# Windowed-attention scores from 64x64 tiles of TensorE, and q, k and output turns ahead of the probability turns

### Which function is being tuned?

```python
# q, k, v: (4 batches, 8 heads, 576 positions, 64), fp32; the score stage is what the change touches
scores = q @ k.T / 8
rel = pos[:, None] - pos[None, :]
mask = (rel >= 0) & (rel < 128)                 # causal, a window of 128 keys
scores = where(mask, scores - slope[h] * rel, -1e9)
attn = softmax(scores)
x = (attn @ v) as (2304, 512)
x = soft_moe(x, phi, w1, w2)                    # 8 experts with 4 slots each, softmax over tokens and over slots
h = x @ w_in
out = (h * clip(h + 3, 0, 6) / 6) @ w_out       # 512 -> 2048 -> 512
```

### What was edited?

`scores` splits the 128 queries into two halves of 64. The first half is multiplied by keys 0 to 191 of the 256 (those of the tile before, then its own), the second by keys 64 to 255; the 64 keys outside the window of the half are not computed. Each half is a tile of 64 columns of TensorE, so the four matmuls of a pair of heads use four 64x64 tiles. k in SBUF is laid out with its ring of three tiles innermost, so 192 keys are one run; where the ring wraps (`n % KRING == 0`) they are two runs of 128 and 64. In a period, `turn_probs(m - 1)` stands behind the turns of q, k and outputs (and the matmuls of the slot sums) instead of ahead of them. `fill_unused` writes once, at the start, the columns that no matmul of scores writes any more and that `merge` reads; it takes the place of matmuls at the start that only occupied the engine.

```diff
-    k_t = place("k_t", [P, KRING, PAIRS, P], early + 12288)
+    k_t = place("k_t", [P, PAIRS, KRING, P], early + 12288)
...
-                parts = ([(0, P, n - 1)] if n % TILES else []) + [(P, R, n)]
                 for i in range(2):
                     a = 2 * half + i
-                    for c0, keys, nk in parts:
-                        for j in range(2):
-                            side = j * HD
-                            o = i * 2 * P + c0
-                            ins = pe.matmul(ps_s[m % 2][0:R, j, o:o + keys], q_t[side:side + HD, n % 2, a, 0:R],
-                                            k_t[side:side + HD, nk % KRING, a, 0:keys], start=True, stop=True)
+                    for rows, c0, c1 in ((0, 0, P + HD), (HD, HD, 2 * P)):
+                        if rows >= R:
+                            continue
+                        if n % TILES == 0:
+                            runs = [(P, c1, n)]
+                        elif n % KRING:
+                            runs = [(c0, c1, n - 1)]
+                        else:
+                            runs = [(c0, P, n - 1), (P, c1, n)]
+                        for first, last, nk in runs:
+                            key = first - (P if nk == n else 0)
+                            for j in range(2):
+                                side, o = j * HD, i * 2 * P
+                                ins = pe.matmul(ps_s[m % 2][rows:rows + HD, j, o + first:o + last],
+                                                q_t[side:side + HD, n % 2, a, rows:rows + HD],
+                                                k_t[side:side + HD, a, :, :].rearrange("p r c -> p (r c)")
+                                                [:, nk % KRING * P + key:nk % KRING * P + key + last - first],
+                                                start=True, stop=True)
                 ins.then_inc(scored, 1)
...
+            def fill_unused(i):
+
+                for j in range(2):
+                    whole = ps_s[i][:, j, :]
+                    pe.matmul(whole[:, P + HD:3 * P - HD], ident[:, :], ident[:, :], start=True, stop=True)
+                    pe.matmul(whole.rearrange("p (x y) -> p x y", y=HD)[:, 0:8:7, :], ident[:, :],
+                              ident[:, :].rearrange("p (x y) -> p x y", y=HD), start=True, stop=True)
+
             pe.wait_ge(ident_ready, 1)
-            occupy(5, bank[5])
+            fill_unused(0)
...
-            occupy(1, bank[5])
             for m in range(UNITS - 1):
                 if m == 0:
                     scores(0)
                     turn_half(k_in, ps_b, 1, k_ld[0], k_turned)
-                    occupy(2, bank[5])
+                    fill_unused(1)
                     scores(1)
...
-                if m >= 1:
-                    turn_probs(m - 1)
                 if batch_at(m, CMAX_AT) is not None:
...
                 if output_in(m) is not None:
                     turn_o(output_in(m))
                     route(output_in(m))
+                if m >= 1:
+                    turn_probs(m - 1)
                 if m >= 2:
                     attend(m - 2)
```

More of the change, by code:

```diff
@@ L503, in turn_k @@
                 R = rows_of(n)
-                act.activation(k_t[:, n % KRING, :, 0:R], ps_b[:, :].rearrange("p (a m) -> p a m", m=P)[:, :, 0:R],
+                act.activation(k_t[:, :, n % KRING, 0:R], ps_b[:, :].rearrange("p (a m) -> p a m", m=P)[:, :, 0:R],
                                ACT.Copy).then_inc(k_copied, 1)
@@ L544, in _ @@
             act.wait_ge(k_turned, 1)
-            act.activation(k_t[:, 0, 2:4, :], ps_b[:, CHUNK:2 * CHUNK].rearrange("p (a m) -> p a m", m=P),
+            act.activation(k_t[:, 2:4, 0, :], ps_b[:, CHUNK:2 * CHUNK].rearrange("p (a m) -> p a m", m=P),
                            ACT.Copy).then_inc(k_copied, 1)
@@ L661, in _ @@
             dve.wait_ge(k_half_turned, 1)
-            dve.tensor_copy(k_t[:, 0, 0:2, :], ps_b[:, 0:CHUNK].rearrange("p (a m) -> p a m", m=P))\
+            dve.tensor_copy(k_t[:, 0:2, 0, :], ps_b[:, 0:CHUNK].rearrange("p (a m) -> p a m", m=P))\
                .then_inc(k_half_copied, 1)
@@ L763, in _ @@
                     dve.wait_ge(k_turned, 2)
-                    dve.tensor_copy(k_t[:, 1, :, :], ps_b[:, :].rearrange("p (a m) -> p a m", m=P))\
+                    dve.tensor_copy(k_t[:, :, 1, :], ps_b[:, :].rearrange("p (a m) -> p a m", m=P))\
                        .then_inc(k_copied, 1)
```

### What does the profiler show before the change?

The page is one execution under the profiler, slowest core; times in us unless marked ns, Lnnn a source line. Parts: engine busy times, 40 slices in busy tenths (PEclk is TensorE's granted clock), DMA queues, the critical chain, the costliest instruction groups (busy, mean ns, idle before and its releaser), DMA issues.

```text
span 419.4 us, 9756 instructions
## 1 busy us (share of the span) xinstructions
PE 410.2 (98%) x3472; PEld 333.6 (80%) x3472; DVE 243.5 (58%) x716; ACT 213.8 (51%) x610; POOL 48.4 (12%) x97
## 2 busy tenths in 40 slices
PE   8799999999999999999999999999999999999996
PEld 7688888888888876537688888888888888888885
DVE  4568888778778786305686444444444444353532
ACT  4878878777677731004585343433434343434341
POOL 2333133233213310200000000000000000000000
PEclk9999999999999999999999999999999999999999
DMA  9968989899699798999701000010101000010101
GB/s 176 256 187 247 260 248 236 250 235 274 178 234 263 243 335 314 390 386 396 290 2 51 0 31 21 0 50 0 50 0 50 0 21 29 0 50 0 50 0 52
DMA packets 76164, 61.37 MB, mean 146 GB/s; under 512 B 57952, under 2 KB 57952, under 8 KB 76128
## 3 DMA queue, kind: packets, MB, share of 16 engines
q1 hardware_dynamic: 74032, 60.37, 48.1%
q10 hardware_dynamic: 2096, 0.52, 0.7%
HBM read 56.16 MB, written 4.72 MB: 145 GB/s over the span
## 4 chain that ended last, share of the span: by engine, by line
PE 93%; ACT 4%; issue 1%; DVE 1%; POOL 0%; POOLq 0%
PE probs_turned L1277 23%; PE out_turned L1277 22%; PE scores L997 7%; PE probs_turned L1006 5%; PE scores L1263 4%; PE out_turned L1022 4%; PE routes L1050 4%; PE out_turned L1026 3%; PE scores L1172 3%; PE scores L1197 3%; ACT probs L526 3%; PE turns L1037 2%; PE turns L959 2%; PE probs_turned L1317 1%; PE routes L976 1%
## 5 line engine op out<-in xcount | busy, mean ns | idle before, releaser
L898 DVE SCALAR_TENSOR_TENSOR g<-u,scores 128x512 f32<-128x512 f32 x71 | 48.9, 688 | 97.4 <-ACT u L590 97.4
L595 ACT ACTIVATE g_hi<-g 128x512 fp32r<-128x512 f32 x71 | 44.9, 632 | 110.0 <-PE out_turned L1277 109.9
L526 ACT ACTIVATE probs<-probs,rowmin 128x128 f32<-128x128 f32 (+1 forms) x160 | 61.9, 392 | 1.3 <-DVE rowmin L682 1.3
L1277 PE MATMUL probs_turned<-w_out_hi,g_hi 128*128 128x512 f32 x136 | 53.8, 396 | 0.0
L1277 PE MATMUL probs_turned<-w_out_lo,g_hi 128*128 128x512 f32 x136 | 53.0, 395 | 0.0
L1277 PE MATMUL probs_turned<-w_out_hi,g_lo 128*128 128x512 f32 x136 | 53.0, 389 | 0.0
L1277 PE MATMUL out_turned<-w_out_hi,g_hi 128*128 128x512 f32 x136 | 52.9, 389 | 0.0
L1277 PE MATMUL out_turned<-w_out_hi,g_lo 128*128 128x512 f32 x136 | 52.9, 389 | 0.0
L1277 PE MATMUL out_turned<-w_out_lo,g_hi 128*128 128x512 f32 x136 | 52.3, 389 | 0.0
L904 DVE TENSOR_TENSOR g_lo<-g,g_hi 128x512 fp32r<-128x512 f32 x71 | 48.6, 685 | 1.8 <-ACT g_hi L595 1.8
L590 ACT ACTIVATE u<-scores 128x512 f32<-128x512 f32 x71 | 41.4, 583 | 0.6 <-PE scores L1263 0.6
(11 more groups left out here) (189 smaller groups left out, 645.7 us busy)
## 6 DMA issues: line engine op xcount, KB each, us to landing
weight_ring<-in_moe_w_dram SPq DMA_DIRECT2D x30, 1024.0 KB, 7.9
out_dram<-y SPq DMA_DIRECT2D x18, 256.0 KB, 2.0
weight_ring<-in_moe_w_out_dram SPq DMA_DIRECT2D x8, 512.0 KB, 12.9
q_in<-in_q_dram SPq DMA_DIRECT2D x15, 256.0 KB, 4.7
k_in<-in_k_dram SPq DMA_DIRECT2D x14, 256.0 KB, 4.6
v_in<-in_v_dram SPq DMA_DIRECT2D x11, 256.0 KB, 5.0
weight_extra<-in_moe_w_dram SPq DMA_DIRECT2D x2, 1024.0 KB, 7.5
weight_ring<-in_moe_w_in_dram SPq DMA_DIRECT2D x8, 256.0 KB, 10.4
```

The costliest lines, as they stand in the source:

```text
L526: act.activation(probs[0:R, m % 2, h, :], probs[0:R, m % 2, h, :], ACT.Exp, bias=rowmin[0:R, m % 2, h:h + 1], scale=-1.0, accum_out=rsum[0 ...
L595: act.activation(g_hi[:, p % 2, :], g_sb[:, p % 4, :], ACT.Copy).then_inc(ghi_ready, 1)
L898: dve.scalar_tensor_tensor(out=g_sb[:, p % 4, :], in0=u_sb[:, p % 2, :], scalar=6.0, in1=bank[p % 4], op0=ALU.min, op1=ALU.mult).then_inc( ...
L1277: return pe.matmul(bank[4 + kk][:, :], g[:, p % 2, i * CHUNK + kk * P:i * CHUNK + (kk + 1) * P], w[:, c, :], start=(p == 0 and i == 0 and ...
```

### What were the times without the change?

| what | value |
|---|---|
| median of 3 executions | 421.44 us (421.27 to 421.98) |
| span of the profiled execution | 419.4 us |
| TensorE (PE) busy | 410.2 us, 98% of the span, 3472 matmul records |
| VectorE (DVE) / ScalarE (ACT) busy | 243.5 us (58%) / 213.8 us (51%) |
| scores, L997 | 576 records, 40.7 us busy |
| exponentials, ACT L526 | x160, 392 ns each |
| copy of turned probabilities, ACT L518 | x40, 555 ns each |
| merge, DVE L672 | x32, 694 ns each; bias and minimum, L682, x160, 285 ns each |
| granted TensorE clock | full in every slice |
| DMA busy share, by stretch | 0.86 to 0.90 from 20 to 140 us, 1.03 to 1.05 from 165 to 200 us |
| from 60 to 100 us, 40 us long | PE busy 39.54, DVE 31.94, ACT 30.09 us |

### What was predicted before the run?

TensorE was taken to bound the attention. Cheaper scores 6.5 us, plus 1 us, minus 2 us for new waits and later loads, made about 5.5 us less: 416 us, range 411.8 to 421.

### Did it help?

Slower: a run takes 3.6% more time than it did.

The changed kernel takes 436.87 us (435.19 to 438.14, 4 runs) against 421.36 us for the kernel before: ratio 1.0361, 95% interval 1.0341 to 1.0382. It is 15.5 us slower, where about 5.5 us less was forecast.

The account below looks back on a forecast made before the run.

Parts of the forecast that it names:

- Bound by TensorE: Attention, 60 to 100 us: TensorE busy 39.54 of 40 us, other engines wait for it, its waits for exponentials 1.8 us.
- The new order covers the exponentials and gives back up to 1.8 us: Attention: probability turn delayed 0.88 to 1.28 us by turns and routes, covering its wait; at most 1.8 us back.
- some 2 us taken off for new waits and later loads: Attention and after: 2 us deducted for new waits and for loads behind the attention not coming earlier by as much.
- The ScalarE loop: Attention: probability turn, copy, q copy, four exponentials and handover take 3.65 us, close to TensorE's shortened period.
- The scores: Attention scores: a full unit falls from 1.09 to about 0.82 us; 24 units at 0.27 us give 6.5 us.
- The fills at the start give next to nothing: Start of the kernel: the fills were claimed to give next to nothing; no separate size in us.
- The strongest way to slower, column tiles that don't run beside each other,: Scores: with rows split too, a pair of heads costs 0.82 us, not 0.54; near 433 us; chance of slower 0.12.

### Why was the prediction wrong?

The change does two things: it computes the scores in 64x64 tiles of TensorE without the keys outside the window of each half, and it puts the turn of the probabilities behind the turns of q, k and outputs and behind the routes. The measured 436.9 us against 421.4 comes from the second. With the new order alone on the kernel before, the time was 439.1 us; with the new scores and the old order it was 418.8 us.

**The main cause.** The route of an output (logits of the soft-MoE) and the turned k share a PSUM bank, so the route waits until ScalarE has copied k out, and ScalarE makes that copy behind the four exponentials of the unit before. In the kernel before, TensorE turned the probabilities of that unit meanwhile, and the wait did not show. In the changed kernel the probability turn stands behind the route. So the way from one probability turn to the next became copy, q copy and exponentials, 2.7 us, then k copy, 0.6, then route, 0.84: some 4.2 us, where TensorE has 3.1 us of work of its own. In the changed kernel's trace, from the end of one probability turn to the start of the next, it is 3.7 to 4.2 us where the route alone stands there and 4.4 to 6.2 us where a slot maximum or slot sum does too; the same stretch of the kernel before lasts 2.7 to 2.9 us. TensorE is idle for 16.4 us ahead of routes, slot maxima and slot sums between 20 and 140 us. With the k copy moved ahead of the exponentials, nothing else changed, TensorE's waits ahead of them were gone and the time fell by 16.3 us, to 420.6 us. It is not the wait for k alone, though: with the route alone put back behind the probability turn the time was still 431.2 us. The turns of q and k, still ahead of the probability turn, leave TensorE too little work in the stretch in which ScalarE copies q as well (2.3 us for its 2.7), and slot maxima and sums still waited for k.

**Bound by TensorE: right for the kernel before, wrong for the changed one.** The prediction read 39.54 busy us out of 40 and 1.8 us of waits for exponentials, and took the attention as bound by TensorE's work alone, so that another order of it costs next to nothing. The busy share said that TensorE had enough work ahead of each thing it waits for; it did not say how much room there was. The changed order used the room up.

**"The new order covers the exponentials and gives back up to 1.8 us": the step that failed.** With some 2 us taken off for new waits and later loads, the forecast had the new order cost about 1 us net. It cost 18.1 us with the new scores (436.9 against 418.8 us with the old order) and some 17 us without them (439.1 us). The step counted the 0.88 to 1.28 us of turns and routes as cover for the wait, and did not ask what those instructions themselves wait for. The kernel's code shows it: `route`, `turn_max`, `spread_max` and `sum_slots` wait for `k_copied` before their first matmul, and ScalarE's `turn_k` stands at the top of the next period, behind `exps`. Cover must be free to run when it is reached, and it must stand in the stretch that lacks it. The turns of q and k are free to run, but moved ahead of the probability turn they are gone from the stretch in which ScalarE needs most. The output turn meets both: with that one instruction group ahead of the probability turn and the old order otherwise, the new scores took 416.6 us. That this is near the 416 us of the forecast confirms nothing, since the forecast was for another order.

**The ScalarE loop: seen, and sized almost right, but put in the wrong place.** The prediction gave 3.65 us to probability turn, copy, q copy and exponentials and took off 2 us for it. Measured, the part without the turn is 2.7 us in even to odd periods and about 2.2 us in the others; with the turn 3.3 and 2.8. What was missed is that each must be set against TensorE's work between those two turns, not against an average period. With the new order in even periods only, no route waits for k, yet the time was 431.4 us: TensorE has 1.85 us of work against 2.7 on one side, and 4.0 against 2.2 on the other. Moving the k copy ahead of the exponentials in that version made it 442.1 us, the opposite of what it did to the changed kernel: where no route waits for k, the copy only lengthens ScalarE's way. Both follow from the same account.

**The scores: right.** A full unit fell from 1.09 to 0.81 us, as forecast (0.82); one where the ring of k wraps took 0.88. The Trainium skill, page "TensorEngine Tiling (Array Packing)", section "Overview", has the array as four independent tiles of 64x64; the trace agrees, since 16 records of up to 192 columns end in 0.81 us, half of the 1.64 us that the prediction had for tiles that don't run beside each other. Of the gain, 24 units at 0.21 to 0.28 us or some 6 us, about 4.6 us arrived in the time: 416.0 us with the new scores, the output turn ahead and the fills on VectorE, against 420.6 us for the kernel before with the same order. Where the last 1.5 us or so went was not isolated. By the starts of the probability turns in these two traces, the third batch became 1.5 us shorter, what its six units are worth, but the first only 0.8 and the second 1.1 us.

**"The fills at the start give next to nothing": not refuted.** Writing the unused columns by VectorE instead took the changed kernel from 436.9 to 435.6 us, and the version with only the output turn ahead from 416.6 to 416.0 us; neither difference is clear of noise.

**The strongest way to slower, column tiles that don't run beside each other,** priced at 433 us, did not happen. The number came near the result by luck; the cause was another.

### What carries over to other kernels?

Before moving an instruction ahead of another in an in-order queue, list its waits, and find where in its own engine's queue each releaser stands: if the releaser sits behind the very work that the overtaken instruction waits for, the move puts both in series. A loop through two engines is set, for each leg by itself, by the longer of the two engines' ways between the hand-overs; a busy share near 100% hides how much room a leg has. Such an account, with durations read from the traces, was used to forecast five reorderings here. Three came within its range, one of them 21 us slower than the kernel before; two came 0.2 and 2.3 us above it, because small matmuls that also waited for the k copy had been left out of the sums. So every instruction of a leg has to be in the account, also those that stand only in some periods.

### What did the runs show of the hardware that was not expected?

At the start the profile's granted clock reads 1.00 in both versions with the output turn ahead, but the durations differ. With matmul fills, four records of 128-column matmuls took 0.86 us (7.33 to 8.19), 0.21 us each, and records stayed so long until 9.0 us. With the old occupying matmuls, four records took 0.45 us at 7.10, 0.11 us each. That the factor of about 2 is the step between TensorE's two levels, 1.2 and 2.4 GHz, is an inference from the durations, which the granted clock does not bear out. In the slow case the eight fill records had ended, at 3.67 us, before the first turn of q started at 3.79; with the occupying matmuls, ten records lasted until that turn had started, 4.09 against 3.88 us. No run here isolates this.
